# Moving one q tile's transposes behind the score and value products of their step, and reordering two copies on ScalarE

**Trace summary.** The page is one execution under the profiler, slowest core; times in us unless marked ns, Lnnn a source line. Parts: engine busy times, 40 slices in busy tenths (PEclk is TensorE's granted clock), DMA queues, the critical chain, the costliest instruction groups (busy, mean ns, idle before and its releaser), DMA issues.

```text
span 718.6 us, 12443 instructions
## 1 busy us (share of the span) xinstructions
PE 705.7 (98%) x3908; PEld 632.5 (88%) x3908; DVE 386.6 (54%) x692; ACT 336.5 (47%) x737; POOL 203.0 (28%) x252
## 2 busy tenths in 40 slices
PE   8999999999999999999999999999999999999998
PEld 7889999899998889888888889888999998989887
DVE  5999898998989875564636555132311131122112
ACT  4898888989888953343324454231111111111110
POOL 2536574655747872000000374061000000000000
PEclk9999999999999999999999999999999999999999
DMA  8676867668666001000020132131200020001001
GB/s 178 156 166 153 203 132 182 157 142 198 134 157 148 13 1 33 1 7 0 0 64 1 55 128 89 30 117 45 88 1 0 1 88 0 0 0 45 1 0 46
DMA packets 59521, 53.10 MB, mean 74 GB/s; under 512 B 33888, under 2 KB 48736, under 8 KB 58528
## 3 DMA queue, kind: packets, MB, share of 16 engines
q1 hardware_dynamic: 57920, 52.29, 28.9%
q10 hardware_dynamic: 1568, 0.39, 0.3%
HBM read 23.57 MB, written 3.15 MB: 37 GB/s over the span
## 4 chain that ended last, share of the span: by engine, by line
PE 87%; DVE 4%; DMA 3%; ACT 2%; issue 2%; POOL 1%; SPq 0%; ACTq 0%; POOLq 0%; DVEq 0%
PE psum L713 78%; PE psum L729 7%; DMA chunks<-chunks 3%; DVE chunks L1285 1%; DVE row_min L1329 1%; PE psum L944 1%; PE psum L805 1%; ACT chunks L1085 1%; DVE chunks L1293 1%; ACT o_main L1072 1%; PE psum L837 1%; ACT x L1119 0%; SPq L368 0%; ACT chunks L1072 0%; DVE res L1556 0%
## 5 line engine op out<-in xcount | busy, mean ns | idle before, releaser
L713 PE MATMUL psum<-chunks 128*128 128x512 f32 (+2 forms) x1200 | 254.7, 359 | 1.6 <-ACT x L1119 1.5
L713 PEld LDWEIGHTS psum<-chunks 128*128 128x128 f32 x1200 | 210.1, 188 | 26.0 <-ACT x L1119 2.5
L1538 DVE SCALAR_TENSOR_TENSOR al<-psum,ah 128x384 fp32r<-128x384 f32 x64 | 35.7, 558 | 201.2 <-ACT ah L1263 201.2
L713 PE MATMUL psum<-uTh,chunks 128*128 128x384 f32 x512 | 141.6, 339 | 0.0
L1263 ACT ACTIVATE ah<-psum 128x384 fp32r<-128x384 f32 x64 | 31.5, 493 | 221.3 <-PE psum L713 221.3
L1285 DVE TENSOR_TENSOR chunks<-psum,chunks 128x384 fp32r<-128x384 f32 x242 | 128.3, 550 | 12.6 <-ACT chunks L1072 10.4
L713 PE MATMUL psum<-chunks,ah 128*128 128x512 f32 x384 | 121.9, 399 | 0.0
L522 POOL TENSOR_TENSOR chunks<-raw,chunks 128x512 f32 (+4 forms) x48 | 68.1, 1444 | 169.7 <-ACT chunks L1072 168.4
L713 PE MATMUL psum<-chunks,v_split 128*128 128x384 f32 x384 | 112.0, 373 | 1.6 <-ACT o_main L1072 0.9
L729 PE MATMUL psum<-ident,x 128*128 128x128 f32 x660 | 107.0, 276 | 3.6 <-DVE chunks L1285 2.8
L729 PEld LDWEIGHTS psum<-ident,x 128*128 128x128 f32 x660 | 81.3, 141 | 18.6 <-DVE chunks L1285 6.8
(11 more groups left out here) (89 smaller groups left out, 589.1 us busy)
## 6 DMA issues: line engine op xcount, KB each, us to landing
chunks<-chunks SPq DMA_DIRECT2D x15, 576.0 KB, 4.7
raw<-in_moe_w_ch_dram SPq DMA_DIRECT2D x32, 256.0 KB, 2.8
chunks<-chunks SPq DMA_DIRECT2D x15, 384.0 KB, 6.3
vn<-in_v_dram SPq DMA_DIRECT2D x16, 192.0 KB, 3.7
out_dram<-res SPq DMA_DIRECT2D x12, 256.0 KB, 2.1
chunks<-chunks SPq DMA_DIRECT2D x15, 192.0 KB, 6.4
x<-in_q_dram SPq DMA_DIRECT2D x14, 192.0 KB, 2.9
chunks<-in_bucket SPq DMA_DIRECT2D x14, 192.0 KB, 3.8
```

Of the source, the lines that this page charges most:

```text
L713: return nc.tensor.matmul(dst, a, b, start=start, stop=stop)
L1538: nc.vector.scalar_tensor_tensor(out=al[:, f % 2, :], in0=bank(f % 2, HALF), scalar=0.0, in1=ah[:, f % 2, :].bitcast(F32), op0=ALU.max, op ...
```

**Starting point.**

| what | us |
|---|---|
| time, median of 3 runs (lowest to highest) | 720.23 (720.1 to 720.41) |
| time of the profiled execution | 720.46 |
| its span | 718.6 |
| PE busy (share of the span) | 705.7 (98%) |
| PEld busy | 632.5 (88%) |
| DVE busy | 386.6 (54%) |
| ACT busy | 336.5 (47%) |
| PE busy of the 27 us from 168 to 195 | 26.67 |
| DVE, ACT busy of the same 27 us | 24.31, 23.43 |

**Reference program.**

```python
q_bits = (np.einsum('bhsd,dk->bhsk', q, proj) > 0)          # k_bits likewise, 6 bits each
mask = q_bucket[:, :, :, None] == k_bucket[:, :, None, :]
scores = np.where(mask, scale * np.matmul(q, k.transpose(0, 1, 3, 2)), -1000000000.0)
attn = np.exp(scores - np.max(scores, axis=-1, keepdims=True))
attn = attn / (np.sum(attn, axis=-1, keepdims=True) + 1e-09)
attn_out = np.matmul(attn, v)
...
x = _moe_ref(x=attn_out, ...)    # relu-squared MLP with a sigmoid gate
return _moe2_ref(x=x, ...)       # token mixing, then an MLP of width 2048
```

**Modification.** On TensorE, a prep in a step with kt = 3 (that is prep 1, in step -3, the second half of q) is issued after the score tile and the values of its step; the other preps stay ahead of them. On ACT, the high part of a prep is issued before the output copies of the same step. Of the preps only prep 0 (step -4, kt = 2) shares its step with output copies, and there these are two half-partition copies, `o_cross` and `o_main`.

```diff
@@ TensorE, round_ @@
-                    if present and kind == "prep":
+                    if present and kind == "prep" and kt != LAG:
                         wait(pe, *bank_free(p, use, first, last, end))
                         prep(p + 1, i, dst)
...
-                    if present and kind != "prep":
+                    if present and (kind != "prep" or kt == LAG):
                         wait(pe, *bank_free(p, use, first, last, end))
-                        if kind == "bits":
+                        if kind == "prep":
+                            prep(p + 1, i, dst)
+                        elif kind == "bits":
                             bit_products(p + 1, i, dst)
@@ ScalarE, round_ @@
                     weights_high(p, m)
-                    if kt == LAG - 1 and not (first and u == 0):
-                        copy_parts(4 * p + u - 1, p + (u - 1) // 4, (u - 1) // 2 % 2, (u - 1) % 2)
                     use = EXTRA.get(m)
                     if use and has(use, first, last):
                         kind, i = use
                         if kind == "prep":
                             prep_high(p + 1, i, ring_bank(*use))
+                    if kt == LAG - 1 and not (first and u == 0):
+                        copy_parts(4 * p + u - 1, p + (u - 1) // 4, (u - 1) // 2 % 2, (u - 1) % 2)
```

**Effect.** The edit cost 0.77% of the run time.

The kernel became slower: 725.83 us (median of 6 runs, 725.18 to 727.7) against 720.32 us for the kernel before beside it (median of 6). The ratio is 1.0077, with a 95% interval of 1.0067 to 1.0087. The profiled execution has a span of 723.7 us, 5.1 us more than before, at the same granted clock of 1.00.

A forecast was written before the change was run, and what follows sets the result against it. TensorE was taken to bound the kernel, so only its stalls count. Values were to gain 0.5 us a round, given back before prep 2, leaving 0.3 us in six rounds: 719.9 us, between 717.5 and 721.2.

The forecast's parts named there:

- The stalls that the change takes away are worth up to 0.7 us a round: TensorE, steps -4 to -1: 0.4 us before prep 1, 0.2 at step -2's weights, with restarts some 0.7 a round.
- The copy that empties bank 7 stays where it is, since prep 0's high part fits in ScalarE's idle time ahead of it: ScalarE, before step -3's values: the copy still ends at 169.48, so values start near 169.5, not 170.08: 0.5 us won.
- From an empty bank 7 to prep 2 takes about 2.1 us: Values 0.51, prep 1's transposes 0.49, less a tenth of overlap, high part 0.51, low part 0.55: done about 171.55.
- a longer chain: Values and prep 1 up to prep 2: a quarter microsecond longer than summed makes the kernel slower; chance 0.12.
- The half microsecond is given back, and six rounds save 0.3 us: TensorE at prep 2: it starts at about 171.6 either way, leaving 0 to 0.1 us a round, 0.3 in six.

**Why the prediction was wrong.**

The prediction was 719.9 us, between 717.5 and 721.2: a gain of half a microsecond a round that is given back one step later. The kernel took 725.83 us, 5.5 us more than the 720.32 before. The main cause: putting prep 0's high part (ScalarE's share of the first transposes for the next pair, made in step -4) ahead of the output copies on ScalarE placed the copies behind a wait for a transfer, and the other half of the change put prep 1 (the second such transposes, made in step -3) behind value products that wait for these copies. With two of the three transfers left out, the changed kernel took 721.85 us, so about 4.0 of the 5.5 us hang on that wait.

Prep 0's high part overwrites the buffer that the transfer empties. In the round read here the transfer lands 1.5 us after step -4's weights begin. In the order before, the high part's turn came after the two copies (0.95 us), 0.76 us after the landing; ahead of them, its turn came about 0.5 us before the landing. ScalarE stood still for it in each of the six rounds. Timeline of ACT after, the row of prep 0's high part in each round:

```profile
47.06 0.49 ACT L1087 ACTIVATE chunks<-psum 128x384 fp32r<-128x384 f32 x1 [0.89 <-DMA chunks<-chunks]
...
78.33 0.49 ACT L1087 ACTIVATE chunks<-psum 128x384 fp32r<-128x384 f32 x1 [0.50 <-DMA chunks<-chunks]
...
109.66 0.49 ACT L1087 ACTIVATE chunks<-psum 128x384 fp32r<-128x384 f32 x1 [0.57 <-DMA chunks<-chunks]
...
140.98 0.49 ACT L1087 ACTIVATE chunks<-psum 128x384 fp32r<-128x384 f32 x1 [0.56 <-DMA chunks<-chunks]
...
172.28 0.49 ACT L1087 ACTIVATE chunks<-psum 128x384 fp32r<-128x384 f32 x1 [0.52 <-DMA chunks<-chunks]
...
203.62 0.49 ACT L1087 ACTIVATE chunks<-psum 128x384 fp32r<-128x384 f32 x1 [0.57 <-DMA chunks<-chunks]
```

The delay reaches TensorE in three steps: the copies empty bank 7, where the value products gather, late; the values of step -3 wait for bank 7; and prep 1, now behind the values, hands its bank late to prep 2.

Point by point:

- *The stalls that the change takes away are worth up to 0.7 us a round.* The idle time before transposes did fall, but only by 1.0 us in all: each round lost a stall of 0.26 us before prep 1 and gained one of 0.16 to 0.17 us before prep 2. With TensorE's order changed alone the values started 0.54 us earlier in the round, and the kernel took 720.69 us against 720.62 (1.0002, 0.9992 to 1.0011). The half microsecond was given back there, in size as predicted but in another place: at the weights of step -2, whose bank (prep 0's) comes free no earlier while ScalarE keeps its order. Whether prep 2 would have taken it back with both halves and copies on time, as the prediction had it, no run shows.
- *The copy that empties bank 7 stays where it is, since prep 0's high part fits in ScalarE's idle time ahead of it.* This is the step that failed. The copies ended 2.99 us after step -4's weights began instead of 2.25, 0.74 us late. Two terms were missed. The first is the wait for the transfer: with two of its three transfers left out in the changed kernel, the copies ended at 2.48 and the kernel took 721.85 us, so 0.51 us a round is that wait. The kernel before with the same transfers left out took 720.46 us, unchanged. The second, by the rows, is room: the idle time ahead of the copies was 0.29 us before, the high part takes 0.49, and the copies still ended 0.23 us late when the wait was gone.
- *From an empty bank 7 to prep 2 takes about 2.1 us.* This sum held. Prep 2 began 2.17 us after the copies ended in the changed kernel (173.74 to 175.91), and 2.17 us with two of the transfers left out (171.11 to 173.28). The prediction put the right chain behind the wrong start. Its only way to a slower kernel, at a chance of 0.12, was a longer chain; a late start of it was not among its rivals.
- *The half microsecond is given back, and six rounds save 0.3 us.* Instead each round lost time, and the six losses make up the whole. From the start of step -4's weights in one round to the same row in the next took 30.50 to 30.53 us before, and after the change 31.66 and then 31.26 to 31.34: 4.31 us more over the five gaps. The sixth round adds 0.78 up to its step 0 (5.88 us before, 6.66 after), 5.1 us in all, as the span grew. The first round lost more, since it waited 0.89 us for the transfer.
- *Both halves are needed for the loss.* TensorE's order changed alone cost nothing measurable; ScalarE's order changed alone took 722.31 us against 720.62 (1.0028, 1.0012 to 1.0044). There the copies were just as late (0.80 us), but the values had 0.60 us to spare behind prep 1, and prep 1 itself did not wait for them. Together they cost 5.5 us: moving prep 1 behind the values used up that spare time and made prep 1 a follower of the copies.

A wait at the front of ScalarE's order held back work that was ready: in the round from 170.75 us, the values to be copied ended at 171.92, and the copy began at 172.79, right behind the instruction that waited for the transfer. The Trainium skill ("PSUM — Partial Sum Buffer", section "Engine vs sequencer instructions") calls the queues of ScalarE, VectorE and GpSimd strict first-in, first-out. The trace agrees.

**What to carry to other kernels.**

Before moving an instruction forward on an in-order engine, list every wait in front of it, not only the one that the move is about, and find when each was met in the trace before: a wait that was always met shows no idle row, because the work ahead of it hid it. Compare the landing with the instruction's new turn, not with its old one; here the transfer landed 0.76 us before the old turn and about 0.5 us after the new one, because the move skipped 0.95 us of copies and 0.29 us of idle time. And where two moves are made together, ask whether one makes the other's slack its own path: here each alone cost 0 and 1.7 us, and the pair 5.5.

**What was not expected of the hardware.**

ScalarE's instructions do not all follow each other at the same distance. Before the change prep 0's high part (0.49 us) was followed by a full-height copy after 0.39 us (169.51 to 169.90), so that the two overlap by 0.10 us; in the changed kernel with two of the three transfers left out the same instruction was followed by the half-height `o_cross` only after 0.52 us (169.64 to 170.16). The half-height `o_main`, which has no wait of its own, also followed `o_cross` without overlap (0.48 us after it, for 0.47 us). That points to the shape rather than to waits, but no run here separates the two.
